# Unit 0 of a fused mixer and MLP kernel: ScalarE's rounding and VectorE's subtraction of a weight piece placed by two slot tables

### What does this kernel compute?

```python
# mixer: per batch and head a complex decaying state, 768 steps
S_re, S_im = (ar * S_re - ai * S_im + kv, ar * S_im + ai * S_re)   # kv = outer(k[t], v[t])
y[:, :, t] = einsum('bhd,bhde->bhe', q[:, :, t], S_re)
x = y as (3072, 384)
# first MLP, hidden width 2048
h = x @ w_in
g = h * clip(h + 3.0, 0.0, 6.0) / 6.0
x2 = g @ w_out
# second MLP, hidden width 1024
out = ((x2 @ w1) * (x2 @ w2) @ w3) @ w_out2
```

### Which lines change?

Slots are written (unit, slot). Before, both halves of a piece were in one slot. Now a table for ScalarE and one for VectorE give the slots, and the order of pieces 3 and 6 is exchanged. The two pieces of text in `steps` produce the same steps in the same slots as before, in another notation.

| piece | H and L before | H after | L after |
|---|---|---|---|
| 0, 1, 4 | (-1,7), (-1,8), (-1,9) | the same | the same |
| 2 | (0,1) | (0,0) | (0,2) |
| 5 | (0,3) | (0,1) | (0,3) |
| 6 | (0,7) | (0,2) | (0,4) |
| 3 | (0,5) | (0,4) | (0,5) |
| 7 | (0,9) | (0,8) | (0,9) |

```diff
-        ORDER_W = (0, 1, 4, 2, 5, 3, 6, 7)
-        SPLIT_W = {(-1, 7): (0,), (-1, 8): (1,), (-1, 9): (4,), (0, 1): (2,), (0, 3): (5,), (0, 5): (3,), (0, 7): (6,), (0, 9): (7,)}
+        ORDER_W = (0, 1, 4, 2, 5, 6, 3, 7)
+        HIGH_W = dict(zip(((-1, 7), (-1, 8), (-1, 9), (0, 0), (0, 1), (0, 2), (0, 4), (0, 8)), ORDER_W))
+        LOW_W = dict(zip(((-1, 7), (-1, 8), (-1, 9), (0, 2), (0, 3), (0, 4), (0, 5), (0, 9)), ORDER_W))
...
+        CHAIN = {-1: (None, 0, 0, 0, 1, 2, 3, 4, 5, 6, 8, 9, 16, 17),
+                 0: (3, 4, 5, 6, 7, 8, 9, 10, 11, 12, 13, 14, 15, 15),
+                 1: (0, 1, 2, 3, 4, 5, 6, 7, 8, 9, 10, 11, 12, 13)}
...
-            if u == -1:
-                return [(1, t) for t in {0: (1, 2, 3), 1: (4,), 2: (5,), 3: (6,), 4: (7,), 5: (8,), 6: (9,), 8: (10,), 9: (11,)}.get(sl, ())]
-            if u == 0:
-                return {15: [(2, 12), (2, 13)], 0: [(1, 12)], 1: [(1, 13)]}.get(sl, [(2, sl - 3)] if sl >= 3 else [])
-            return [(u + 2, sl)] if u + 2 < NU and sl < 14 else []
+            if u + 2 >= NU:
+                return []
+            late = [(u + 1, t) for t, at_ in enumerate(CHAIN.get(u - 1, ())) if at_ == FT1 + sl]
+            return late + [(u + 2, t) for t, at_ in enumerate(CHAIN[min(u, 1)]) if at_ == sl]
...
-                    for i in SPLIT_W.get((u, sl), ()):
-                        split_H(act, i)
+                    if (u, sl) in HIGH_W:
+                        split_H(act, HIGH_W[u, sl])
...
-                    for i in SPLIT_W.get((u, sl), ()):
-                        split_L(dve, i)
+                    if (u, sl) in LOW_W:
+                        split_L(dve, LOW_W[u, sl])
```

More of the change, by code:

```diff
@@ L290, in mixer_mlp_kernel @@
         PADS = 12
-        ORDER_W = (0, 1, 4, 2, 5, 3, 6, 7)
-        SPLIT_W = {(-1, 7): (0,), (-1, 8): (1,), (-1, 9): (4,), (0, 1): (2,), (0, 3): (5,), (0, 5): (3,), (0, 7): (6,), (0, 9): (7,)}
+        ORDER_W = (0, 1, 4, 2, 5, 6, 3, 7)
+        HIGH_W = dict(zip(((-1, 7), (-1, 8), (-1, 9), (0, 0), (0, 1), (0, 2), (0, 4), (0, 8)), ORDER_W))
+        LOW_W = dict(zip(((-1, 7), (-1, 8), (-1, 9), (0, 2), (0, 3), (0, 4), (0, 5), (0, 9)), ORDER_W))
         def w_ready(i):
             return ORDER_W.index(i) + 1
+        CHAIN = {-1: (None, 0, 0, 0, 1, 2, 3, 4, 5, 6, 8, 9, 16, 17),
+                 0: (3, 4, 5, 6, 7, 8, 9, 10, 11, 12, 13, 14, 15, 15),
+                 1: (0, 1, 2, 3, 4, 5, 6, 7, 8, 9, 10, 11, 12, 13)}
         def steps(u, sl):
             if u == -2:
-                return [(0, sl)] + [(1, 0)] * (sl == 15)
-            if u == -1:
-                return [(1, t) for t in {0: (1, 2, 3), 1: (4,), 2: (5,), 3: (6,), 4: (7,), 5: (8,), 6: (9,), 8: (10,), 9: (11,)}.get(sl, ())]
-            if u == 0:
-                return {15: [(2, 12), (2, 13)], 0: [(1, 12)], 1: [(1, 13)]}.get(sl, [(2, sl - 3)] if sl >= 3 else [])
-            return [(u + 2, sl)] if u + 2 < NU and sl < 14 else []
+                return [(0, sl)] + [(1, 0)] * (sl == FT1 - 1)
+            if u + 2 >= NU:
+                return []
+            late = [(u + 1, t) for t, at_ in enumerate(CHAIN.get(u - 1, ())) if at_ == FT1 + sl]
+            return late + [(u + 2, t) for t, at_ in enumerate(CHAIN[min(u, 1)]) if at_ == sl]
         W4 = x2_sb
```

### What did one profiled run look like?

The page is one execution under the profiler, slowest core; times in us unless marked ns, Lnnn a source line. Parts: engine busy times, 40 slices in busy tenths (PEclk is TensorE's granted clock), DMA queues, the critical chain, the costliest instruction groups (busy, mean ns, idle before and its releaser), DMA issues.

```text
span 939.9 us, 14826 instructions
## 1 busy us (share of the span) xinstructions
PE 879.1 (94%) x5721; PEld 806.7 (86%) x5721; DVE 497.0 (53%) x797; ACT 430.7 (46%) x653; POOL 71.6 (8%) x64
## 2 busy tenths in 40 slices
PE   6976977799999999998999999999999999999996
PEld 3655877698998989998989999998888888888885
DVE  5797578688688687697687443742121111111111
ACT  5755565666656646745755323742122222222211
POOL 1000000000000000000000000002221131312121
PEclk9997999999999999999999999999999999999998
DMA  9678331633433333334342325201020202010001
GB/s 350 200 232 268 53 94 43 169 94 94 119 95 104 109 94 110 103 109 119 84 114 61 95 59 186 92 18 42 1 68 1 68 1 68 1 37 31 4 30 36
DMA packets 65753, 85.86 MB, mean 91 GB/s; under 512 B 8208, under 2 KB 51856, under 8 KB 65680
## 3 DMA queue, kind: packets, MB, share of 16 engines
q1 hardware_dynamic: 65680, 84.87, 30.2%
HBM read 45.22 MB, written 11.01 MB: 60 GB/s over the span
## 4 chain that ended last, share of the span: by engine, by line
PE 56%; DVE 14%; ACT 13%; issue 10%; SPq 4%; DMA 2%; DVEq 0%; ACTq 0%
PE hb L950 11%; PE hb L809 8%; PE acc L829 8%; PE acc L972 8%; PE bQ L950 5%; PE bR L950 5%; PE acc L903 3%; DVE g_sb L1265 3%; PE bP L972 3%; DVE gL L1218 2%; DVE x_sb L1155 2%; ACT t_sb L1054 2%; SPq L344 1%; ACT gH L1044 1%; PE hb L903 1%
## 5 line engine op out<-in xcount | busy, mean ns | idle before, releaser
L809 PE MATMUL hb<-xHL,winH 128*128 128x384 f32 x768 | 163.2, 347 | 9.7 <-DMA xHL<-yHL 9.6
L829 PE MATMUL acc<-gH,woutH 128*128 128x384 f32 x384 | 129.8, 338 | 17.7 <-DVE gL L1218 10.7
L1044 ACT CAST gH<-g_sb 128x384 fp32r<-128x384 f32 x128 | 65.8, 514 | 172.6 <-DVE g_sb L1265 172.6
L809 PEld LDWEIGHTS hb<-xHL,winH 128*128 128x128 f32 x768 | 134.2, 192 | 12.4 <-DMA xHL<-yHL 10.4
L1356 POOL TENSOR_TENSOR pL<-p_sb,pH 128x512 fp32r<-128x512 f32 x48 | 67.0, 1395 | 856.4 <-ACT pH L1105 856.4
L829 PE MATMUL acc<-gH,woutL 128*128 128x384 f32 x384 | 128.9, 336 | 0.0
L829 PE MATMUL acc<-gL,woutH 128*128 128x384 f32 x384 | 128.6, 335 | 0.0
L1265 DVE SCALAR_TENSOR_TENSOR g_sb<-t_sb,hb 128x384 f32<-128x384 f32 x128 | 70.9, 554 | 94.4 <-ACT t_sb L1054 88.2
L1054 ACT ACTIVATE t_sb<-hb,cst 128x384 f32<-128x384 f32 x128 | 74.1, 579 | 59.7 <-PE hb L809 59.5
L829 PEld LDWEIGHTS acc<-gH,woutH 128*128 128x128 f32 x384 | 72.3, 188 | 22.2 <-issue 19.1
L809 PE MATMUL hb<-xHL,winL 128*128 128x384 f32 x384 | 88.3, 338 | 0.0
(11 more groups left out here) (152 smaller groups left out, 1588.9 us busy)
## 6 DMA issues: line engine op xcount, KB each, us to landing
F<-QKc SPq DMA_DIRECT2D x48, 146.2 KB, 3.1
F<-QKs SPq DMA_DIRECT2D x48, 146.2 KB, 3.1
xHL<-yHL SPq DMA_DIRECT2D x48, 144.0 KB, 2.7
QKs<-in_qk_x_dram SPq DMA_DIRECT2D x8, 768.0 KB, 5.5
AR<-in_a_re_x_dram SPq DMA_DIRECT2D x8, 576.0 KB, 3.9
AI<-in_a_im_x_dram SPq DMA_DIRECT2D x8, 576.0 KB, 5.4
v_sb<-in_v_dram SPq DMA_DIRECT2D x24, 192.0 KB, 2.6
x_dram<-x_sb SPq DMA_DIRECT2D x24, 192.0 KB, 2.1
```

Source lines behind the costliest of these rows:

```text
L809: mm = pe.matmul(o, w[:, kk * DF1 + ft * P:kk * DF1 + (ft + 1) * P], xv(u)[:, 2 * kk + part, :], start=(i == 0), stop=(i == 8))
L829: mm = pe.matmul(acc[m][:, 0:UNIT], w[:, ft * DM + m * P:ft * DM + (m + 1) * P], gg[:, (n % 3) * UNIT:(n % 3 + 1) * UNIT], start=(ft == 0 ...
L1044: act.copy(gH[:, (n % 3) * UNIT:(n % 3 + 1) * UNIT], g_sb[:, :]).then_inc(s["hswish_high"], 1)
```

### What were the times without the change?

| what | before |
|---|---|
| time, median of 3 (lowest to highest) | 940.62 us (940.35 to 945.43) |
| time of the profiled execution | 941.65 us |
| its span | 939.9 us |
| TensorE matmuls busy | 879.1 us, 94% |
| VectorE busy | 497.0 us, 53% |
| ScalarE busy | 430.7 us, 46% |
| TensorE busy, 100 to 150 us of the span | 9.36, 7.04, 7.91, 8.45, 5.66 us of each 10 us |
| TensorE busy, 190 to 210 us and 230 to 240 us | 9.94, 9.95 and 10.00 us of each 10 us |
| one `split_H` on ScalarE, one `split_L` on VectorE | 1.45 to 1.50 us, 1.75 to 1.76 us |
| loads of pieces 5, 6 and 7, issued by SyncE | 81.28 to 82.81 us of the span |

### What did the forecast say?

The prediction took TensorE as nearly always busy from unit 1 on, so only its idle time near unit 0 could be won: 10.9 - 2 = 8.9 us, and 940.6 - 8.9 = 931.7 us, between 929.2 and 935.5 us.

### What happened to the run time?

The edit saved 1.2% of the run time.

The changed kernel took 931.31 us (median of 4, 929.85 to 932.32) against 940.91 us before (median of 4, 940.35 to 945.43). The ratio is 0.9876, with a 95% interval of 0.9854 to 0.9899. The profiled execution took 932.32 us, with a span of 930.5 us.

What follows compares the result with a forecast made beforehand.

Steps and rivals of the forecast that it cites:

- VectorE waits for roundings: Unit 0, slots 5 and 9: VectorE waits 5.12 and 3.29 us for ScalarE to round the piece, then subtracts for 1.76 us.
- Taking the splits out of slot 7: Unit 0: the change leaves slot 7 without splits; VectorE was put about 6 us earlier after that slot.
- that exchange in slot 4: Unit 0, slot 4: it gets a subtraction more than before, while TensorE is busy without a break to about 105 us.
- TensorE recovers its idle time but 2 us: Near unit 0: TensorE's five waits, 10.9 us, all go but about 2 us of the 3.37 at the transposes, leaving 8.9 us.
- slots 0 to 4 give TensorE nothing: Unit 0: TensorE is busy without a break to about 105 us, so these slots bring no gain.
- VectorE 3 us ahead: Unit 0: VectorE about 3 us earlier at the end of slot 5, 6 us after slot 7, 9.5 us after slot 9.
- the waits of unit 1: Start of unit 1: they hang on the same ScalarE and VectorE chain, which moves whole, so 8.9 us reaches the end.
- Loads: Early pieces: loads issued by 82.8 us, landed by 90.7 us; ScalarE comes to piece 5 at about 91.7 us.
- the strongest way to a slower kernel: Slots 0 to 2: a rounding finds its piece not landed, delaying later relus by up to 5 us; 943 us, slower 0.01.

### Why was the prediction right?

The forecast was 931.7 us, between 929.2 and 935.5 us, and the measured time is 931.31 us.

**The main cause.** In slots 3, 5, 7 and 9 of unit 0 ScalarE has long steps of the mixer. The kernel before put both halves of a split behind them, and so the slot was a series: ScalarE's steps, its rounding (1.5 us), VectorE's subtraction (1.8 us), then gL, while VectorE had stood idle up to 5.12 us. Rounding a slot or more ahead takes the first half out of that slot and lets the subtraction run in what was VectorE's idle time, beside ScalarE's steps. Slots 3, 5, 7 and 9, from one start of VectorE's gate to the next, went from 7.44, 8.01, 7.59 and 8.74 us to 4.23, 4.78, 4.38 and 5.51 us: 3.2 us each, which is the rounding and the subtraction together. In slot 7 that is because the changed kernel has no split there; with the subtraction left in it and only the rounding early, slot 7 took 5.52 us, 2.1 us less than before. With only the roundings moved and all subtractions in their old slots the kernel took 930.17 us against 942.15 us, the whole gain. With only the last piece's rounding moved, from slot 9 to slot 8, it took 938.64 us against 942.3 us, and slot 9 alone got shorter, by 3.2 us.

**VectorE waits for roundings: right, but half of the reason.** The prediction named VectorE's wait for a rounding of its own slot. A kernel with the roundings left where they were and the subtractions a slot later had no such wait in unit 0, and took 941.91 us against 942.15 us, the same. The rounding still stood before ScalarE's relu, for which VectorE then waited (4.46 us after slot 5), and the subtractions lengthened the slots in which VectorE had no idle time (slot 6 from 6.28 to 7.95 us, slot 10 from 5.33 to 7.00 us). What counts is that each half stands where its own engine has time: the rounding in a slot where ScalarE has little to do, the subtraction in one where VectorE waits for ScalarE's long steps. With both halves together in ScalarE's light slots the kernel took 938.77 us, and with both together in the changed kernel's slots of subtraction 941.99 us, both against 942.15 us.

**Taking the splits out of slot 7: no gain that the times show.** The prediction counted on it. With a subtraction in slot 7 as before and only the roundings early, the time was as good (930.17 us against 942.15 us): slots 1 and 7 were then 1.7 and 1.1 us longer than in the changed kernel, but slot 4 was 1.7 us shorter, since it has no subtraction there. The changed kernel pays for that exchange in slot 4 (5.72 us against 4.06 us), as was said in the prediction.

**TensorE recovers its idle time but 2 us: right.** Of five waits of 10.93 us in all, 1.45 us remained before the transposes and 0.27 us before one `gemm2`, and a new wait of 1.08 us came before the scores, 2.8 us together. From 100 us on to the last slot of unit 0 TensorE was idle 12.3 us before (two more waits of 0.62 and 0.72 us among them) and 3.6 us after, a difference of 8.7 us where the prediction had 8.9 us. The prediction also had slots 0 to 4 give TensorE nothing, and that holds: its first matmul of slot 6 started at 106.51 us before and at 106.65 us after.

**From the slots to the end: two misses that cancel.** The prediction put VectorE 3 us ahead at the end of slot 5, 6 us after slot 7 and 9.5 us after slot 9, and had TensorE unable to follow all of it. Measured were 4.6, 7.8 and 11.0 us (133.46 us against 144.47 us after slot 9), so the slots up to 5 were priced 1.6 us too low, even with the first gate of unit 0 0.8 us later than before. TensorE did follow: unit 1 began 11.0 us earlier (157.65 us against 168.66 us), 2.1 us more than the 8.9 us of idle time that the prediction counted. Part of that is clock, which a sum of idle times leaves out. Before, TensorE's longest wait (3.37 us) was followed by a granted clock of 0.52 from 123 to 126 us; after the change that wait was 1.45 us and the clock stayed at 1.00. With 0.91 from 120 to 123 us, that is an estimated 0.09 x 3 + 0.48 x 3 = 1.7 us of matmul time won back.

The second miss goes the other way. The prediction let the waits of unit 1 move as a whole. The wait at its start did (2.74 us against 2.72 us), but the clock did not: the changed kernel had a granted clock of 0.63 from 158 to 162 us and of 0.65 from 170 to 174 us, where the kernel before had 1.00 all through unit 1's start, and at the end of the span 9.4 us were left of the 11.0 us. So the sum of the prediction came out to 0.5 us in the profiled executions partly by luck. Most of the loss lies behind the wait of unit 1 for ScalarE, which copies unit 0's output out of the accumulators (`x_sb` in the rows). TensorE in the changed kernel:

```profile
170.63 0.41 PE L833 MATMUL acc<-gH,woutH 128*128 128x384 f32 x1 [2.68 <-ACT x_sb L413]
...
206.45 0.52 PE L849 MATMUL bQ<-cst,QKc 128*128 128x128 f32 x3 [0.86 <-issue]
```

and in the kernel before:

```profile
181.36 0.41 PE L829 MATMUL acc<-gH,woutH 128*128 128x384 f32 x1 [2.60 <-ACT x_sb L409]
...
215.89 0.52 PE L845 MATMUL bQ<-cst,QKc 128*128 128x128 f32 x3 [0.84 <-issue]
```

From the one row to the other the changed kernel took 35.82 us and the kernel before 34.53 us, so 1.3 of the 1.6 us are lost here. The kernel with only the roundings early, which had waited 1.50 us there and kept the full clock from 170 us on, took 34.53 us too.

The windows of the two traces, each from about 0.65 us before the first matmul of unit 1 (stretch, its length, TensorE busy, weight loads, VectorE, ScalarE, GpSimd, granted clock, DMA share, GB/s); the changed kernel:

```profile
157.00:160.00 3.00, 2.35 (x7) 2.35 (x8) 2.84 (x4) 0.64 (x2) 0.00 (x0) 0.60 0.81 238
160.00:163.00 3.00, 3.00 (x16) 3.00 (x16) 3.00 (x7) 0.58 (x1) 0.00 (x0) 0.83 0.98 306
```

and the kernel before:

```profile
168.00:171.00 3.00, 2.33 (x13) 2.34 (x14) 2.84 (x4) 1.09 (x3) 0.00 (x0) 1.00 0.78 231
171.00:174.00 3.00, 2.64 (x16) 2.32 (x14) 3.00 (x7) 0.14 (x1) 0.00 (x0) 1.00 0.95 308
```

In the first stretch both are busy for 2.3 us, and the changed kernel did 7 matmuls where the kernel before did 13, after an idle time of the same length. That the clock fell in one and not in the other is read from the traces; why it did is not settled by any run here.

**Loads: right.** The prediction had all of the early pieces landed by 90.7 us. ScalarE began the roundings of pieces 2, 5 and 6 at 87.98, 92.58 and 95.58 us without any idle time before them, so the strongest way to a slower kernel did not come up.

**What is left.** With the five splits of unit 0 left out altogether, the kernel took 928.65 us against 941.45 us. That is 2.7 us less than the changed kernel's 931.31 us, which is not clear of the spread between executions; the slots show it. Slots 0 to 10 then took 48.93 us, against 63.67 us before and 51.82 us in the changed kernel. So the change takes away 11.85 us of the 14.74 us that the splits cost in these slots, four fifths; the rest is slot 2 (a rounding and a subtraction more than the slot has time for, 1.2 us) and slot 4 (1.7 us).

The Trainium skill, page "Perfetto Trace Analysis", section "Optimization Strategy", advises to find the gaps on the limiting engine, to see what blocks it, and to make that dependency start sooner. The runs agree: making the roundings start sooner brought 12.0 us, by the medians. They add that taking the blocked instruction away from the wait, by putting the subtraction a slot later, brought 0.2 us.

### What carries over to other kernels?

When two engines hand work to each other in lockstep, the length of a slot is a series of both, and a job with one half on each engine costs the sum of its halves if both stand behind the other engine's long work. List for each slot which engine has idle time, and put the producing half into a slot where its engine is light and the consuming half into a slot where its engine waits; each engine has a table of its own for that. Price it by gate-to-gate times of the slots: one moved piece gave 3.2 us in its slot, as slots 3 and 5 did too, while slot 7 gave 2.1 us with its subtraction kept, and each subtraction put into a slot without idle time took 1.2 to 1.7 us back. A kernel with the job left out tells how much is left to win. Where an engine's waits change, the clock of its matmuls can change too, and idle time alone does not give the whole price: here that was an estimated 1.7 us won and 1.3 us lost.

### What did the runs show of the hardware?

The granted clock after a short idle time was not the same from kernel to kernel. After an idle time of 2.70 to 2.74 us at the start of unit 1, the first matmuls ran at full clock in the kernel before, and at a granted clock of 0.62 over 4 us in the kernel without splits:

```profile
154.00:158.00 4.00, 2.98 (x9) 2.98 (x10) 3.46 (x5) 1.02 (x2) 0.00 (x0) 0.62 0.79 231
158.00:162.00 4.00, 4.00 (x23) 4.00 (x23) 3.47 (x7) 0.97 (x2) 0.00 (x0) 0.95 0.84 238
```

Granted clocks between 0.5 and 1 over such a stretch are means over its two levels, 1.2 and 2.4 GHz. Between the start of unit 1 and the end, where such stretches lie, the changed kernel lost 1.6 us of its lead, and the times of one and the same kernel spread over up to 6.7 us (940.07 to 946.79 us in 25 executions of the kernel before), so a difference of 1 us between two placings, like that of 930.17 and 931.31 us here, does not rank them.

A switch of ScalarE's function tables took 1.28 us, twice in slot 9, and the activation started right behind it (129.07 us to 130.37 us in the changed kernel). The Trainium skill, page "ScalarE: Activation LUTs", section "What ACT_TABLE_LOAD costs", gives about 1283 ns for the load and 1380 ns more for a drain. The trace agrees with the first figure and shows no second one; by this trace a switch costs 1.3 us in this kernel, not 2.7 us.
